# Attention and two feed-forward layers on one core: the first pair's row sums inverted in two parts, its transposes copied by VectorE alone, and differences of x put in front of the copy of values

## What was changed

The inverses and row sums are now stored by a unit's place in the order of work and no longer by its number. For pair 0 VectorE inverts the first five sums behind the first unit of slot 1 and the other four behind the fifth; GpSimd begins with the first five. Before, all nine were inverted behind the fourth. In slot 2 VectorE makes all four copies of pair 0's transposes (fills 2 and 3 behind the sixth unit, 0 and 1 at the end); before, ScalarE made the copies of fills 0 and 2. In slots 12 to 15 `attention_extra` now comes in front of `copy_x`. The waits are counted anew for this (`copied`, and `guard_ready` and `inverse_ready` one higher).

```diff
--- before.py
+++ after.py
@@ -40,6 +40,7 @@
 EARLY_UNITS = [4, 6, 9, 9]
 EDGE_UNITS = 3
 GUARD_IN = 1
+FIRST_PART = 5
 FILL_COL = [0, 512, 1024, 1408]
 FILL_COLS = [512, 512, 384, 256]
 PT_COLS = sum(FILL_COLS)
@@ -311,13 +312,27 @@
 
             return x_quarter(x_lo, t, name) if name in PLACE else xt_lo[t % 2][:, MOVING_LO[name]]
 
+        def act_fills(p):
+
+            return [] if p == 0 else [0, 2, 3] if p in ACT_THIRDS else [0, 2]
+
+        def dve_fills(p):
+
+            return [2, 3, 0, 1] if p == 0 else [1] if p in ACT_THIRDS else [1, 3] if p >= PAIRS - 2 else [3, 1]
+
         def act_copies(p):
 
-            return 2 * p + len([i for i in ACT_THIRDS if i < p])
+            return sum(len(act_fills(i)) for i in range(p))
 
         def dve_copies(p):
 
-            return 4 * p - act_copies(p)
+            return sum(len(dve_fills(i)) for i in range(p))
+
+        def copied(p, fill):
+
+            if fill in act_fills(p):
+                return pt_act, act_copies(p) + act_fills(p).index(fill) + 1
+            return pt_dve, dve_copies(p) + dve_fills(p).index(fill) + 1
 
         def hi_done(t, name):
 
@@ -523,10 +538,13 @@
 
             def normalise(p):
                 r = p % 2
-                pool.wait_ge(inverse_ready, p + 1)
-                for u in ORDER:
+                for n, u in enumerate(ORDER):
+                    if p == 0 and n == 0:
+                        pool.wait_ge(inverse_ready, 1)
+                    elif n == (FIRST_PART if p == 0 else 0):
+                        pool.wait_ge(inverse_ready, p + 2)
                     m = probs_of(p, u)
-                    pool.tensor_scalar(m, m, inverse[:, r, u:u + 1], 1.0, ALU.mult, ALU.mult).then_inc(probs_ready, 1)
+                    pool.tensor_scalar(m, m, inverse[:, r, n:n + 1], 1.0, ALU.mult, ALU.mult).then_inc(probs_ready, 1)
 
             def first_weights_hi(n):
                 pool.wait_ge(raw_landed[n], 32)
@@ -600,9 +618,8 @@
                     pe.wait_ge(qk_landed[p % QK_RING], 32 * (p // QK_RING + 1))
                     pe.wait_ge(biased, UNITS * (p - 1) + EDGE_UNITS)
                 if p >= 3:
-                    pe.wait_ge(pt_act, act_copies(p - 2))
-                    if p - 3 not in ACT_THIRDS:
-                        pe.wait_ge(pt_dve, dve_copies(p - 3) + 1)
+                    pe.wait_ge(*copied(p - 3, 2))
+                    pe.wait_ge(*copied(p - 3, 3))
                 scores(p, 3).then_inc(scores_ready, 1)
                 tail_scores(p).then_inc(scores_ready, 1)
 
@@ -623,10 +640,8 @@
                 pe.wait_ge(probs_ready, UNITS * p + EARLY_UNITS[fill])
                 if fill == 2:
                     pe.wait_ge(biased, UNITS * min(p + 2, PAIRS - 1) + EDGE_UNITS)
-                elif fill == 0 and p > 0:
-                    pe.wait_ge(pt_act, act_copies(p))
-                elif fill == 1 and p > 0:
-                    pe.wait_ge(pt_dve, dve_copies(p))
+                elif fill < 2 and p > 0:
+                    pe.wait_ge(*copied(p - 1, fill))
 
                 def turn(at, of):
                     at -= FILL_COL[fill]
@@ -668,7 +683,8 @@
 
                 r = p % V_RING
                 m = pt[p % 2]
-                pe.wait_ge(pt_act, act_copies(p + 1))
+                if p > 0:
+                    pe.wait_ge(pt_act, act_copies(p + 1))
                 pe.wait_ge(pt_dve, dve_copies(p + 1))
                 pe.wait_ge(v_landed[r], 32 * (p // V_RING + 1))
                 if p > 0:
@@ -857,10 +873,10 @@
                 n = ORDER.index(u)
                 act.wait_ge(biased, UNITS * p + n + 1)
                 if p >= 2 and n == 0:
-                    act.wait_ge(guard_ready, p - 1)
+                    act.wait_ge(guard_ready, p)
                 m = probs_of(p, u)
                 act.activation(m, m, ACT.Exp, bias=neg_max[:, r, u:u + 1], scale=-1.0,
-                               accum_out=row_sum[:, r, u:u + 1]).then_inc(exp_ready, 1)
+                               accum_out=row_sum[:, r, n:n + 1]).then_inc(exp_ready, 1)
 
             def copy_pt(p, fill):
 
@@ -1074,8 +1090,8 @@
             act.dma_start(k_raw[:, 0, 0:FIRST], k_t[0, :, 0:FIRST]).then_inc(qk_landed[0], 16)
             for s in range(PAIRS):
                 for n, u in enumerate(ORDER):
-                    if s in (2, 3) and n < 2:
-                        copy_pt(s - 2, 2 * n)
+                    if s == 3 and n < 2:
+                        copy_pt(1, 2 * n)
                     elif s - 2 in ACT_THIRDS and n == 1:
                         copy_pt(s - 2, 0)
                     elif s - 2 in ACT_THIRDS and n == 2:
@@ -1153,20 +1169,21 @@
                 dve.tensor_tensor_reduce(probs_of(p, u), score_of(u), at, -SCALE, 3e38, ALU.add, ALU.min,
                                          neg_max[:, r, u:u + 1]).then_inc(biased, 1)
 
-            def invert_sums(p):
+            def invert_sums(p, first=0, end=UNITS):
 
                 r = p % 2
                 if p >= 2:
                     dve.wait_ge(probs_ready, UNITS * (p - 1))
-                dve.wait_ge(exp_ready, UNITS * (p + 1))
-                if p < PAIRS - 1:
+                dve.wait_ge(exp_ready, UNITS * p + end)
+                if end < UNITS or p == PAIRS - 1:
+                    to = guarded[:, first:end]
+                else:
                     dve.wait_ge(biased, UNITS * (p + 1) + ORDER.index(GUARD_IN) + 1)
-                    to = score_of(GUARD_IN)[:, 0:UNITS]
-                else:
-                    to = guarded[:, 0:UNITS]
-                dve.tensor_scalar(to, row_sum[:, r, 0:UNITS], 1e-9, None, ALU.add).then_inc(guard_ready, 1)
-                dve.wait_ge(guard_ready, p + 1)
-                dve.reciprocal(inverse[:, r, 0:UNITS], to).then_inc(inverse_ready, 1)
+                    to = score_of(GUARD_IN)[:, first:end]
+                done = 1 if end < UNITS else p + 2
+                dve.tensor_scalar(to, row_sum[:, r, first:end], 1e-9, None, ALU.add).then_inc(guard_ready, 1)
+                dve.wait_ge(guard_ready, done)
+                dve.reciprocal(inverse[:, r, first:end], to).then_inc(inverse_ready, 1)
 
             def copy_pt(p, fill):
 
@@ -1529,21 +1546,27 @@
 
             for s in range(PAIRS):
                 for n, u in enumerate(ORDER):
-                    if s >= 1 and n == (4 if s == 1 else 5 if s >= 4 else 6):
+                    if s == 1 and n == 1:
+                        invert_sums(0, 0, FIRST_PART)
+                    elif s == 1 and n == 5:
+                        invert_sums(0, FIRST_PART, UNITS)
+                    elif s > 1 and n == (5 if s >= 4 else 6):
                         invert_sums(s - 1)
-                    if s == 2 and n == 8 or s > 3 and s - 2 not in ACT_THIRDS and n == 6:
+                    if s == 2 and n == 6:
+                        copy_pt(0, 2)
+                        copy_pt(0, 3)
+                    if s > 3 and s - 2 not in ACT_THIRDS and n == 6:
                         copy_pt(s - 2, 3)
                     bias_scores(s, n, u)
                 if s == 3:
                     copy_pt(1, 3)
+                if s == 2:
+                    copy_pt(0, 0)
                 if s >= 2:
                     copy_pt(s - 2, 1)
-                if s <= 11:
-                    attention_extra(s)
+                attention_extra(s)
                 if s >= 3:
                     copy_x(s - 3)
-                if s > 11:
-                    attention_extra(s)
             last_pairs()
             for n in range(1, FRESH):
                 first_step(n)
```

## The program it belongs to

```python
def reference(q, k, v, moe_w_in, moe_w_out, moe2_w_in, moe2_w_out):   # q, k, v: (4, 8, 576, 64) f32
    scores = q @ k.T / 8, plus an ALiBi bias; keys of the last 128 positions only (0 <= rel < 128)
    attn = exp(scores - max(scores)); attn = attn / (sum(attn) + 1e-9)
    x = heads side by side of (attn @ v)           # (2304, 512)
    h = maximum(x @ moe_w_in, 0);  x = (h * h) @ moe_w_out      # d_ff 2048
    h = x @ moe2_w_in;             return (h * cos(h)) @ moe2_w_out
```

## Where the time went without the edit

| | |
|---|---|
| time, median of 3 runs (range) | 849.83 us (847.87 to 850.18) |
| profiled execution: time, span | 850.25 us, 848.2 us |
| PE, DVE, ACT, POOL busy, share of the span | 99%, 76%, 61%, 10% |
| granted clock, mean | 0.999 |

### Profiler output for the unedited kernel

One profiled execution on the slowest core, in us unless ns is written; L12 is line 12 of the kernel. 1 busy time (PEld: TensorE's weight loads), 2 busy tenths in 40 slices (PEclk: granted clock), 3 DMA queues, 4 the chain that ended last, 5 costly groups with the idle time before them and its releaser, 6 DMA issues.

```text
span 848.2 us, 16159 instructions
## 1 busy us (share of the span) xinstructions
PE 836.3 (99%) x5846; PEld 760.7 (90%) x5846; DVE 645.4 (76%) x1447; ACT 520.1 (61%) x1149; POOL 83.0 (10%) x177
## 2 busy tenths in 40 slices
PE   7999999999999999999999999999999999999998
PEld 5887899999999999999999999899889989899996
DVE  7999888886696776787766787777787677677665
ACT  7999453432343334343333887877787777777774
POOL 7998300000000000000000000000000000000000
PEclk9999999999999999999999999999999999999999
DMA  7776636457679769779768565555575655675522
GB/s 245 249 260 185 252 129 241 165 187 260 237 260 322 264 243 314 283 243 309 284 249 293 174 201 197 186 176 185 198 258 174 202 174 178 211 245 182 178 75 75
DMA packets 72191, 185.34 MB, mean 219 GB/s; under 512 B 7216, under 2 KB 19760, under 8 KB 70064
## 3 DMA queue, kind: packets, MB, share of 16 engines
q1 hardware_dynamic: 71248, 183.23, 63.5%
q10 hardware_dynamic: 864, 1.08, 0.4%
HBM read 141.82 MB, written 42.47 MB: 217 GB/s over the span
## 4 chain that ended last, share of the span: by engine, by line
PE 90%; DVE 5%; POOL 4%; issue 1%; ACT 0%; DVEq 0%
PE psum L741 40%; PE psum L775 23%; PE psum L780 15%; PE psum L782 8%; POOL probs L529 3%; PE psum L680 1%; DVE probs L1153 1%; PE psum L633 1%; PE psum L575 1%; DVE pt L1177 1%; PE psum L592 0%; DVE x L1201 0%; DVE work L1338 0%; DVE x L1184 0%; DVE x L1185 0%
## 5 line engine op out<-in xcount | busy, mean ns | idle before, releaser
L741 PE MATMUL psum<-xt_hi,comb 128*128 128x384 f32 x1344 | 381.7, 336 | 0.4 <-DVE part_c L1289 0.2
L741 PEld LDWEIGHTS psum<-xt_hi,comb 128*128 128x128 f32 x1344 | 246.5, 188 | 11.2 <-issue 0.8
L775 PE MATMUL psum<-wout,g_hi 128*128 128x512 f32 x576 | 178.4, 391 | 0.0
L1343 DVE TENSOR_TENSOR g_lo<-work,g_hi 128x384 fp32r<-128x384 f32 x192 | 102.5, 553 | 74.0 <-ACT g_hi L972 72.6
L780 PE MATMUL psum<-g_hi,wout 128*128 128x512 f32 x384 | 148.8, 391 | 0.0
L972 ACT ACTIVATE g_hi<-work 128x384 fp32r<-128x384 f32 x192 | 97.6, 519 | 71.1 <-DVE work L1338 43.2
L741 PE MATMUL psum<-x_lo,comb 128*128 128x384 f32 x384 | 128.6, 335 | 0.0
L775 PEld LDWEIGHTS psum<-wout,g_hi 128*128 128x128 f32 x576 | 107.2, 188 | 19.0
L775 PE MATMUL psum<-wout,g_lo 128*128 128x512 f32 x288 | 113.2, 393 | 0.0
L782 PE MATMUL psum<-g_hi,wout 128*128 128x256 f32 x384 | 107.5, 280 | 0.0
L885 ACT ACTIVATE part_a<-psum 128x384 f32<-128x384 f32 x48 | 23.6, 491 | 124.7 <-PE psum L741 124.7
(11 more groups left out here) (101 smaller groups left out, 1268.0 us busy)
## 6 DMA issues: line engine op xcount, KB each, us to landing
comb<-comb SPq DMA_DIRECT2D x80, 768.0 KB, 5.5
wout<-wout SPq DMA_DIRECT2D x48, 512.0 KB, 3.3
comb<-comb SPq DMA_DIRECT2D x8, 1792.0 KB, 6.8
comb<-kept SPq DMA_DIRECT2D x8, 1792.0 KB, 6.8
wout_raw<-w_out SPq DMA_DIRECT2D x48, 256.0 KB, 5.7
comb<-comb SPq DMA_DIRECT2D x40, 256.0 KB, 3.2
v_raw<-v SPq DMA_DIRECT2D x16, 512.0 KB, 3.5
raw<-w_in SPq DMA_DIRECT2D x32, 256.0 KB, 7.2
```

The costliest lines, as they stand in the source:

```text
L741: last = pe.matmul(psum[:, H_BANK + i % 2, 0:NH], wi, mi[:, k, :], start=first, stop=True, skip_group_check=True)
L775: last = pe.matmul(psum[:, Y_BANK + c, :], g[:, r, tok], w, start=start and m == 0, stop=True, skip_group_check=True)
L1343: dve.tensor_tensor(g_lo[:, r, cols], work[i][:], g_hi[:, r, cols].bitcast(F32), ALU.subtract)\
```

## Measured

New time over old: 0.9985, so close to no change.

The changed kernel takes 847.63 us (median of 22 runs, 846.82 to 848.79), the kernel before 848.95 us on the same chips (22 runs, 847.78 to 850.18). The ratio is 0.9985, 95% interval 0.9979 to 0.9991: 1.3 us faster (0.8 to 1.8), and within 0.3%. The profiled execution took 847.2 us, span 845.2 us.

A forecast was written before the change was run, and what follows sets the result against it. TensorE bounds the kernel behind the attention, so only the first 95 us, paced by VectorE and GpSimd in turns, can move the end. 849.83 - 0.0 - 1.1 - 0.1 = 848.6 us, range 846.9 to 850.1.

The forecast's parts named there:

- The start: Up to the third pair's inversion: VectorE's added copies, 1.05 us, against 0.90 us of waits; 0.0 us, 0.3 either way.
- Slot 12: VectorE's difference, put ahead of the copy of values, ends just before GpSimd's subtraction; next pair about 1.1 us earlier.
- Slots 13 to 15: The later slots, held by both engines at 5.3 us each: their new order gains only 0.1 us.
- The way to be slower: VectorE's 1.05 us of copies wholly added to the start, collision at 68.5 stays: 850.9 us; chance of slower 0.05.

## Looking back

### Why the prediction's time was right and its sum was not

**The total.** The forecast was 848.6 us from 849.83, 1.2 us less, likeliest within 0.3%; measured were 1.3 us less (ratio 0.9985, 0.9979 to 0.9991). That it fits so closely is luck, as its terms cancel. The start and the end together gave what was credited to slots 12 to 15, and of these the last gave back what the first had won: with the two-part inversion and VectorE's copies but the old order the ratio is 0.9984, with the new order of slots 12 to 14 added 0.9973, with that of slot 15 as well 0.9985.

**The start (forecast 0.0 us, 0.3 either way) was undersized, and this step failed.** It set VectorE's 1.05 us of added copies against 0.90 us of its waits. The trace bears out the parts: the early first pair took the 0.38 us wait for its transposes away, ScalarE's two missing copies the 0.52 us wait at the third pair's inversion (with the two parts alone a wait of 0.57 us stayed there). Times here are counted from the first 128-column bias of slot 0, since the microseconds ahead of it vary by chance. The third pair's inversion came at 11.87 us against 12.13, within the 0.3 either way, but the twelfth pair's at 56.61 against 57.22. What was missed is everything else that moving the copies brings. With two parts and copies but the old order of slots 12 to 15, the kernel took 0.9984 of the time before (0.9976 to 0.9993); with the copies alone 0.9985 (0.9976 to 0.9994); with the two parts alone 1.0002 (0.9993 to 1.0011). That is the main cause of the measured outcome: that VectorE makes the first pair's copies is enough for 1.3 us (0.5 to 2.0), as much as the whole change. It can't be added to the gain of slot 12 below, since in the trace of the copies alone 1.0 us was won in that same slot.

**Where those 1.3 us are** is only partly shown. About 0.5 us are at the very end: SyncE's last wait, for the stores, is 1.7 us in all four kernels with the moved copies and 2.2 or 2.3 in the four without, and the stretch from the second product step to the end is 742.9 to 743.0 us against 743.3 to 743.5. In each of the four traces without the moved copies a load of 8 KB of the program (kind "instruction") lies in the last two microseconds, among the stores:

```profile
q14 instruction: 1, 0.01, 2.1%
```

and in none of the four with them. ScalarE's program is two copies shorter and VectorE's two longer, so a load falling elsewhere is a likely reason; it was not tested. The rest is in the attention. Of the three traces with both parts of the new start two have the twelfth pair's inversion at 56.61 and 56.44 us, against 57.13 to 57.41 in three with the old start; the third has it at 57.84, after a stop of TensorE of 1.55 us. That is some 0.6 us, of which 0.26 are there at the third pair and about 0.33 come between the inversions of the eleventh and the twelfth (5.04 us in place of 5.37); why there, stays open. With the copies alone the third pair's start was even 0.36 us later, and what its trace won, apart from the end, was in slot 12: there VectorE's difference of `x`, in its old place, took 1.20 us and GpSimd's subtraction beside it 1.70, where before they took 2.12 and 1.01. How often that meeting falls out either way in each kernel stays open.

**Slot 12 (forecast 1.1 us) was right in mechanism and size.** The step said that VectorE's difference of `x` was long, 2.12 us, because it met GpSimd's 1.01 us subtraction, and that it would be over before if put ahead of the copy. It took 0.95 us, the thirteenth pair's inversion came 5.78 us behind the twelfth's in place of 7.07, and a stop of TensorE of 1.33 us behind it was gone. In the timed runs the new order of slots 12 to 14 took the kernel from 0.9984 to 0.9973, some 0.9 us, with intervals that overlap. With GpSimd's instruction taken out of the slot and VectorE's order kept it took 1.14 us, and the inversion came 6.08 behind: the meeting is the cause. The Trainium skill ("SBUF — State Buffer", section "SBUF: two separate sides") says that VectorE and GpSimd share a pair of ports, and that of a VectorE instruction with two inputs in SBUF and a GpSimd instruction that reads SBUF one holds the pair to its end while the other blocks; the lengthening by 1.14 us (2.12 against 0.98 for a like difference), about one instruction of GpSimd, agrees. It adds that whichever starts first gets the pair. The starts in the records don't show it so: VectorE's is first in both, 0.29 us ahead in the kernel before, where VectorE lost 1.1 us, and 0.36 us ahead with the copies alone, where GpSimd's took 1.70 us. In both, an earlier multiplication of GpSimd was still running when VectorE's difference started.

**Slots 13 to 15 (forecast 0.1 us of gain) had the wrong sign, so this step failed too.** It counted only what VectorE stops waiting for. That came true in slot 14, where VectorE had waited 0.33 us for the product in front of the copy of values: the next pair came 0.43 us sooner. Slot 13 was as before (5.28 against 5.30 us). In slot 15 the work put in front is not a difference but the low part of a quarter of `x`, which waits 0.24 us for ScalarE and takes 1.18, and TensorE needs the copy of values behind it: it idled 1.14 us in front of that product, where before it hadn't waited. With slot 15 alone put back to the old order the kernel takes 0.9973 of the time before (0.9962 to 0.9983), against the change's 0.9985. With the new order in all four slots and nothing else changed the ratio is 0.9995 (0.9986 to 1.0004): forecast were 1.2 us for this part of the change, measured 0.4, with an interval from 1.2 us gained to 0.3 lost.

**The way to be slower** (all of the copies added, the collision kept, 850.9 us) did not come: VectorE had stood waiting where the copies were put, the third pair came sooner, not later, and the collision was gone.

### What to carry to other kernels

When work is moved in front of a copy that frees a buffer, ask slot by slot who waits for the copy: of four slots with the new order one gained 1.3 us, one 0.4, one nothing, and the last gave 1 us back. When two engines meet on one resource, let the one with idle time behind it pay; here 0.7 us more cost nothing on GpSimd, which had 2.57 us of idle time, while 1.1 us more on VectorE came with a stop of TensorE of 1.33 us. Before two traces are compared, cut the span at marks that can't depend on the change, since 1 us of the 3.0 between these two spans lay ahead of the first changed instruction; and undo each part by itself, since the part with the clear mechanism was not the one that moved the time most.

### What was not expected of the hardware

The first microseconds vary. The first 128-column bias of slot 0 came between 6.09 and 7.51 us in eight traces, though nothing ahead of it differs. TensorE's score products ran at different rates there, with a granted clock of 1.00 from 4 to 8 us in all: in the trace of before, and then of after, from about 5.4 us on:

```profile
5.51 2.26 PE L575 MATMUL psum<-k_raw,q_raw 64*64 64x128 f32 x28
```

```profile
5.35 1.56 PE L593 MATMUL psum<-k_raw,q_raw 64*64 64x128 f32 x28
```

In two other traces TensorE also waited about 0.5 us for a load of `k`. What makes the rate differ, stays open.

TensorE can stand still with all of its data ready: 1.55 us in the transposes of the ninth pair with the two parts and the copies alone, and 0.79 us ("issue") in the same transposes with the order of slots 12 to 15 alone. In both a 16 KB load of the queue q8, kind "instruction", started about 0.8 and 1.7 us ahead of the stop; in the trace of before the like load came near 49 us, some 4 us ahead of these transposes, and there was no stop. But with GpSimd's subtraction moved to slot 15 such a load came at 51.0 us, 1.7 us ahead of the transposes, and they ran through. The data queues moved 340 to 370 GB/s around the first stop and 160 to 310 around the second. The Trainium skill ("Runtime: NRT & Kernel Launch", section "Instruction fetch mechanics") says that each engine's program is refilled in blocks of 16 KB by the sequencer's own queue, at a cost that is mostly hidden. The size agrees; that the refill caused the stop is a guess that was not tested, and the load at 51.0 us speaks against its being enough.
